# One Trainium2 core, attention and two expert layers: store order, a held weight queue, split tables and five digit places

## The chip, the cores and the metric

One core of a Trainium2 chip runs one launch of the kernel. Its engines run side by side, each with a queue worked off strictly in order, and meet at semaphores: TensorE (PE, with its weight loads PEld), VectorE (DVE), ScalarE (ACT), GpSimd (POOL) and SyncE (SP), which here only issues DMAs. The metric is the device time of the launch in microseconds. Lower is better.

## The reference

```python
# q, k, v: (4, 8, 576, 64)
q_d, k_d, v_d = means of q, k, v over 4 neighbouring rows          # 144 rows
out_up = repeat(softmax(q_d @ k_d.T / 8) @ v_d, 4)
out_local = softmax(where(|i - j| < 4, q @ k.T / 8, -1e9)) @ v
x = (out_up + out_local) as (2304, 512)
# experts: E = 8, cap = 288; w_gate (512, 8), w1 (8, 512, 1024), w2 (8, 1024, 512)
logits = x @ w_gate
for idx in argsort(-logits.flatten()):                             # greedy, best logit first
    tok, e = idx // 8, idx % 8
    if assigned[tok] < 0 and counts[e] < cap: assigned[tok] = e; counts[e] += 1
out[mask_e] = relu(x[mask_e] @ w1[e]) @ w2[e]
# last layer: w_in (512, 2048), w_out (2048, 512), alpha (2048)
h = out @ w_in
result = (max(h, 0) + alpha * min(h, 0)) @ w_out
```

## The kernel before, in words

**Attention.** Four batches; each is ten items, four pairs of heads for the pooled part and six blocks of 96 rows for the local part. `AttentionPlan` writes one list of steps, and every engine walks it. For a local block TensorE multiplies, `pe_flip_x` turns the sum back, and ScalarE copies it into one of two buffers `xs` (L580); SyncE stores that buffer to the tensor `x_rows` in DRAM (`store_x`, L221). Copy j waits until the store of j - 2 has landed. SyncE's order is written out by hand in `sync` (L229 to L257): per batch the windows of v of the next batch (six DMAs, L216), then q and k of the batch after the next in two halves of heads (`load_next_qk`, twelve DMAs each, L202), the stores, and the pooled v between them. A half of q and k waits until TensorE has turned the last block of the batch before it, since the buffers are shared.

**The route.** The experts are served in the order in which they fill. Before pass k the kernel finds the expert that fills next, its 288 tokens and its threshold. Each token's best logit becomes a 32-bit key, cut into digit places (`DIGIT_BITS`, six of them). At each place VectorE builds a table: for every token (128 partitions x 18) and every digit value, whether the token's digit is at least this value (`at_least`, L1221 and L1226; its width is 18 x radix). TensorE sums it over the tokens with 18 small products against `choice` (L980), VectorE compares with the room left (`reached`, L1233), one product with ones spreads the answer (L983), VectorE reduces it (L1225) and goes on to the next place. These are pieces 0 to 2 x LEVELS - 1, even ones the tables, odd ones the answers. Behind them come the fullest expert, the ranks, a one-hot table of slots in two halves (L1288) and the ids (L994, L1296), by which GpSimd gathers x in three indirect DMAs (L1548).

**The first route** has nothing beside it but weights: after each table piece VectorE makes the low part of one weight unit (`dve_weights`, L1411, `DVE_UNIT`); a unit is 128 x 512, copied by ScalarE as the high part (L1482) from one of eight slots of `raw`. SyncE refills a slot once its low part is made (`wait_low`), in the order `FIRST_UNITS`.

**The passes.** Pass k works on expert k's tokens: a first half of 10 steps (w1 and w2) and a second half of 18 (w_in and w_out). In step s of the second half TensorE does `pe_third(s)` (12 products of 256 columns) and `pe_fourth(s - 2)` (6 of 512). VectorE does `dve_third(s)` (`neg` L1331 and `act` L1333) and the low part of step s - 1 (`dve_third_low`, L1339), on which `pe_fourth(s - 1)` waits; ScalarE makes the high part between them (L1513). Pass 3 and pass 7 have 384 columns and three blocks. In passes 0 to 6 the route of the next pass is woven in by hand: `PLACES` numbers the half steps (place 0 to 15 are in the first half, place 16 is step 0 of the second, place 17 its step 1, from place 18 on two per step), and `ROUTE` lists the pieces with the number of places after which TensorE takes each. VectorE does a piece behind the `dve_third` and `dve_third_low` of its step. In pass 0 it also makes the low parts of the resident weights w_in and w_out, one per step (`lows_in_second`).

```python
for s in range(SECOND):
    if s < FC2:
        dve_third(e, k, s)
    if 1 <= s < FC2:
        dve_third_low(e, k, s - 1)
    ...
    routing(2 * (FIRST + s))
```

## Time and profile before

| what | us |
|---|---|
| median of 3 runs (919.12, 927.25, 928.58) | 927.25 |
| the profiled execution | 923.29 |
| its span, first to last instruction | 921.3 |
| TensorE, VectorE, ScalarE busy | 848.4, 625.3, 328.1 |
| mean granted TensorE clock | 0.964 |

The span is the time between the first and the last instruction on the core; the execution's own time is 2 us longer. Attention ends near 205 us, the first gather near 243, pass 0 runs from 245 to 329, passes 1 and 2 take 78 us each, pass 3 takes 100, passes 4 to 6 take 78 each, and pass 7 ends the kernel. TensorE's clock is granted as a share of full speed: 1.0 is 2.4 GHz, 0.5 is 1.2 GHz. Below, a row of a timeline is start and length in us, engine, line, operation, output <- input with shapes, and in brackets how long the engine had been idle and what ended that.

### The profile page before, as it was taken

What the parts mean: (1) busy time and instruction counts of PE and PEld (TensorE: products, weight loads), DVE (VectorE), ACT (ScalarE), POOL (GpSimd) and SP (SyncE); (2) the same over time, 40 slices, a digit from 0 to 9 for tenths busy, and PEclk for the clock granted to TensorE, in tenths of its full rate; (3) what the DMA queues carried; (4) which work ended last, traced back from release to release, by engine and by line L of the source; (5) the groups of instructions that cost most, each with busy time, mean ns of one, the idle gap of its engine ahead of it and who ended that gap; (6) DMA issues with size and microseconds to landing.
All of it is one profiled execution on the core that took longest, in us unless ns stands there. A gap on an engine that the chain in (4) does not pass through costs nothing.

```text
span 921.3 us, 19252 instructions
## 1 busy us (share of the span) xinstructions
PE 848.4 (92%) x7220; PEld 754.7 (82%) x7220; DVE 625.3 (68%) x1706; ACT 328.1 (36%) x1041; POOL 145.5 (16%) x186
## 2 busy tenths in 40 slices
PE   7979989872499999999999999999999999999996
PEld 6667768661498889899889988998898899899895
DVE  5474859458678976786796657667867866875432
ACT  2756777732254142133124211431341142143111
POOL 5652736320100110020011001100200110010001
PEclk9998999985599999999999999999999999999999
DMA  7676471014563340231043003301320430340000
GB/s 167 153 165 165 101 175 48 25 53 122 154 206 95 107 129 1 79 118 43 1 142 100 1 5 113 126 1 49 118 71 1 124 115 1 92 130 20 1 1 34
DMA packets 122676, 77.27 MB, mean 84 GB/s; under 512 B 64280, under 2 KB 105240, under 8 KB 122584
## 3 DMA queue, kind: packets, MB, share of 16 engines
q1 hardware_dynamic: 119416, 65.83, 25.9%
q0 software_dynamic: 3168, 10.23, 3.6%
q8 instruction: 57, 0.93, 0.4%
q14 instruction: 35, 0.29, 0.1%
HBM read 66.59 MB, written 9.44 MB: 83 GB/s over the span
## 4 chain that ended last, share of the span: by engine, by line
PE 70%; DVE 14%; ACT 6%; issue 3%; SPq 3%; DMA 2%; POOL 0%; DVEq 0%; ACTq 0%; POOLq 0%
PE banks L959 19%; PE banks L960 18%; PE banks L961 18%; ACT prob L547 5%; SPq L202 3%; DVE onehot L1288 2%; PE banks L980 2%; PE banks L964 1%; DVE neg L1331 1%; PE banks L965 1%; PE banks L283 1%; PE banks L379 1%; PE banks L968 1%; DMA x_rows<-xs 1%; PE banks L1009 1%
## 5 line engine op out<-in xcount | busy, mean ns | idle before, releaser
L1513 ACT CAST hid<-act 128x256 fp32r<-128x256 f32 (+1 forms) x128 | 55.6, 434 | 333.8 <-DVE act L1333 333.8
L959 PE MATMUL banks<-xy,win 128*128 128x256 f32 (+1 forms) x448 | 136.7, 305 | 2.2 <-DVE act L1333 2.2
L961 PE MATMUL banks<-xy,win 128*128 128x256 f32 (+1 forms) x448 | 132.6, 296 | 0.0
L960 PE MATMUL banks<-xy,win 128*128 128x256 f32 (+1 forms) x448 | 132.5, 296 | 0.0
L1331 DVE TENSOR_SCALAR neg<-banks,alph 128x256 f32<-128x256 f32 (+1 forms) x128 | 66.2, 517 | 90.1 <-PE banks L961 76.5
L959 PE MATMUL banks<-wout,hid 128*128 128x512 f32 x288 | 115.9, 403 | 1.2 <-DVE hid L1339 1.2
L960 PE MATMUL banks<-wout,hid 128*128 128x512 f32 x288 | 113.5, 394 | 0.0
L961 PE MATMUL banks<-wout,hid 128*128 128x512 f32 x288 | 112.8, 392 | 0.0
L1548 POOL DMA_INDIRECT rows<-x_rows,id_new x24 | 23.8, 991 | 499.3 <-DVE id_new L1296 494.5
L547 ACT ACTIVATE prob<-banks,nbias 96x102 f32<-96x102 f32 (+1 forms) x256 | 85.9, 350 | 16.4 <-DVE nbias L467 9.9
L959 PEld LDWEIGHTS banks<-xy,win 128*128 128x128 f32 x448 | 85.1, 190 | 5.8 <-DVE act L1333 3.1
L960 PEld LDWEIGHTS banks<-xy,win 128*128 128x128 f32 x448 | 85.1, 190 | 2.5
L961 PEld LDWEIGHTS banks<-xy,win 128*128 128x128 f32 x448 | 85.0, 190 | 0.0
L959 PE MATMUL banks<-hid,w2s 128*128 128x288 f32 x256 | 77.8, 304 | 0.0
L960 PE MATMUL banks<-hid,w2s 128*128 128x288 f32 x256 | 75.3, 294 | 0.0
L961 PE MATMUL banks<-hid,w2s 128*128 128x288 f32 x256 | 75.3, 294 | 0.0
L609 POOL TENSOR_TENSOR prob<-prob,inverse 96x408 f32<-96x408 f32 (+1 forms) x80 | 61.2, 785 | 87.4 <-DVE inverse L481 87.4
L1411 DVE TENSOR_TENSOR w2s<-raw,w2s 128x512 fp32r<-128x512 f32 x64 | 44.1, 690 | 40.2 <-ACT w2s L1482 40.2
L959 PE MATMUL banks<-xy,w1s 128*128 128x288 f32 x224 | 68.5, 306 | 1.2 <-DVE w1s L1411 0.9
L960 PE MATMUL banks<-xy,w1s 128*128 128x288 f32 x224 | 66.6, 297 | 0.0
L961 PE MATMUL banks<-xy,w1s 128*128 128x288 f32 x224 | 66.5, 297 | 0.0
L961 PEld LDWEIGHTS banks<-wout,hid 128*128 128x128 f32 x288 | 54.1, 188 | 12.2
(207 smaller groups left out, 1863.3 us busy)
## 6 DMA issues: line engine op xcount, KB each, us to landing
raw<-in_moe_w SPq DMA_DIRECT2D x128, 256.0 KB, 3.7
qn<-in_q SPq DMA_DIRECT2D x48, 96.0 KB, 2.4
kn<-in_k SPq DMA_DIRECT2D x48, 96.0 KB, 2.4
vn<-in_v SPq DMA_DIRECT2D x8, 576.0 KB
x_rows<-xs SPq DMA_DIRECT2D x24, 192.0 KB, 2.3
raw<-in_moe_w_in SPq DMA_DIRECT2D x16, 256.0 KB, 3.7
raw<-in_moe_w_out SPq DMA_DIRECT2D x16, 256.0 KB, 3.7
vw<-in_v SPq DMA_DIRECT2D x16, 204.0 KB
```

What stands on the lines that cost most here:

```text
L202: e.dma_start(dst[:, r, heads], src[b, heads, r * T:(r + 1) * T].rearrange("h p d -> p h d")).then_inc(qk_in[half], 16)
L547: last = nc.scalar.activation(prob[0:rows, ring, at * width:(at + 1) * width], pS[u % 2][0:rows, g, n * width:(n + 1) * width], ACT.Exp, b ...
L609: nc.gpsimd.tensor_tensor(p, p, inv.unsqueeze(2).to_broadcast([rows, heads, width]), ALU.mult).then_inc(normed, 1)
L959: nc.tensor.matmul(out_ap, a_hi, b_hi, start=start, stop=False)
L960: nc.tensor.matmul(out_ap, a_lo, b_hi, start=False, stop=False)
L961: return nc.tensor.matmul(out_ap, a_hi, b_lo, start=False, stop=stop)
L980: last = nc.tensor.matmul(pR[:, COUNTED:COUNTED + E], flat_onehot[:, t * radix:t * radix + T], choice[:, t, :], start=(t == 0), stop=(t == ...
L1288: ins = v.tensor_tensor(onehot[:, h], bc(slot[:, h], 2, half), bc(f["slot_at"][:], 1, half), ALU.is_equal)
L1331: v.tensor_scalar(neg[:, 0:n], pH[j % 2][:, 0:n], 0.0, alph[:, j:j + 1], ALU.min, ALU.mult).then_inc(neg_made, 1)
L1411: v.tensor_tensor(unit_dst(n, resident, 1), raw[:, raw_slot(k, n)[0], :], unit_dst(n, resident, 0).bitcast(F32), ALU.subtract).then_inc(lo ...
L1513: nc.scalar.copy(hid[:, (FC + j) % 3, 0, 0:CHUNK[k]], act[:, j % 2, 0:CHUNK[k]]).then_inc(h_hi, 1)
L1548: nc.gpsimd.indirect_dma_start(out=rows[0:n, j, :], out_offset=None, in_=x_dram, in_offset=bass.IndirectOffsetOnAxis(ap=id_new[0:n, j:j + ...
```

## The change

The key is cut into five digit places of 6, 6, 6, 7 and 7 bits instead of six of 5, 5, 5, 5, 6 and 6. Each comparison table is written in two halves of nine tokens, and TensorE may begin its sums on the first. The count rows move to the last partitions, with a 64-column lead of zeros in front of the table. In `ROUTE` a table piece now has four places where it had three, and the two one-hot halves stand two places apart. The resident low parts of pass 0 are spread by the list `IN_SECOND`. In the first route a table's weight units are five instead of six, and SyncE waits for the first gather to land before unit 13. In batches 0 and 1 the stores of x are issued between the q and the k part of a load.

```diff
@@ -12,7 +12,7 @@
 MASKED = -1e30
-DIGIT_BITS = [5, 5, 5, 5, 6, 6]
+DIGIT_BITS = [6, 6, 6, 7, 7]
 EPS = 1e-9
@@ -194,10 +194,10 @@
 
-    def load_qk(e, b, half):
+    def load_qk(e, b, half, part=None):
 
         heads = slice(half * H // 2, (half + 1) * H // 2)
-        for dst, src in ((qn, q), (kn, k)):
+        for dst, src in ((qn, q), (kn, k)) if part is None else (((qn, q), (kn, k))[part],):
             for r in range(R):
@@ -220,11 +220,11 @@
 
-    def load_next_qk(e, b, half):
+    def load_next_qk(e, b, half, part=None):
 
...
             e.wait_ge(flipped, PLAN.flipped("qk", b - 1, (1, HP // 2 * (half + 1) - 1, 1)))
-            load_qk(e, b, half)
+            load_qk(e, b, half, part)
 
@@ -242,12 +242,19 @@
                 load_windows(e, b + 1)
-            load_next_qk(e, b + 2, 0)
-            for j in range(2):
-                store_x(e, b, j)
-            load_next_qk(e, b + 2, 1)
-            for j in range(2, 4):
-                store_x(e, b, j)
+            if b == 0:
+                store_x(e, b, 0)
+                load_next_qk(e, b + 2, 0, 0)
+                store_x(e, b, 1)
+                load_next_qk(e, b + 2, 0, 1)
+            else:
+                load_next_qk(e, b + 2, 0)
+                store_x(e, b, 0)
+                store_x(e, b, 1)
+            store_x(e, b, 2)
+            load_next_qk(e, b + 2, 1, 0)
+            store_x(e, b, 3)
+            load_next_qk(e, b + 2, 1, 1)
             if b + 2 < B:
@@ -667,8 +674,8 @@
     g.iota(f["first_wins"][:], pattern=[[-1, E]], base=E, channel_multiplier=0, allow_small_or_imprecise_dtypes=True).then_inc(made, 1)
-    g.iota(f["row_at"][:, 0:2, :], pattern=[[0, 2], [0, E]], base=0, channel_multiplier=1, allow_small_or_imprecise_dtypes=True).then_inc(made, 1)
-    g.iota(f["row_at"][:, 2, :], pattern=[[0, E]], base=1, channel_multiplier=1, allow_small_or_imprecise_dtypes=True).then_inc(made, 1)
+    g.iota(f["row_at"][:, 0:2, :], pattern=[[0, 2], [0, E]], base=(1 << DIGIT_BITS[-1]) - T, channel_multiplier=1, allow_small_or_imprecise_dtypes=True).then_inc(made, 1)
+    g.iota(f["row_at"][:, 2, :], pattern=[[0, E]], base=(1 << DIGIT_BITS[-1]) - T + 1, channel_multiplier=1, allow_small_or_imprecise_dtypes=True).then_inc(made, 1)
     n, tiles, at, cut_at = 8, NT * T // TILE // B, 0, 0
@@ -745,7 +752,7 @@
     ids = sb("ids", [T, NT, JT, 2], BF16)
-    onehot = sb("onehot", [T, NT, SLOTS], BF16)
+    onehot_all = sb("onehot", [T, T - min(1 << bits for bits in DIGIT_BITS) + NT * SLOTS], BF16)
     id_f = sb("id_f", [SLOTS, JT], F32)
@@ -809,9 +816,11 @@
      tie, crossed, home, counted, counts, masked, need, room, penalty, fullest, junk, chosen, closed, expert_i, need1, marks, upto,
-     ranks, take, rank, mem, past, slot, behind, second, third, in_tile, ids, onehot, id_f, id_new, id_now, id_left, raw, alph) = early
-    flat_onehot = onehot[:].rearrange("p t m -> p (t m)")
-    at_least = [flat_onehot[:, 0:NT * j].rearrange("p (t j) -> p t j", t=NT) for j in RADIX]
+     ranks, take, rank, mem, past, slot, behind, second, third, in_tile, ids, onehot_all, id_f, id_new, id_now, id_left, raw, alph) = early
+    AHEAD_OF = T - min(RADIX)
+    onehot = onehot_all[:, AHEAD_OF:AHEAD_OF + NT * SLOTS].rearrange("p (t m) -> p t m", t=NT)
+    at_least = [onehot_all[:, AHEAD_OF:AHEAD_OF + NT * j].rearrange("p (t j) -> p t j", t=NT) for j in RADIX]
+    KINDS = sorted(set(RADIX))
 
@@ -878,8 +887,8 @@
     for i in range(1, 2 * LEVELS):
-        ROUTE.append((i, 0, 2 if i % 2 else 3))
-    ROUTE += [(2 * LEVELS, 0, 2), (2 * LEVELS + 1, 0, 2), (2 * LEVELS + 2, 0, 1), (2 * LEVELS + 2, 1, 1),
+        ROUTE.append((i, 0, 2 if i % 2 else 4))
+    ROUTE += [(2 * LEVELS, 0, 2), (2 * LEVELS + 1, 0, 2), (2 * LEVELS + 2, 0, 1), (2 * LEVELS + 2, 1, 2),
               (2 * LEVELS + 2, 2, 2), (PIECES, 0, 1)]
@@ -903,6 +912,8 @@
 
+    IN_SECOND = [0, 1, 2, 2, 1, 1, 2, 1, 1, 1, 0, 0, 1, 1, 0, 0, 0, 0]
+
     def lows_in_first(k, s):
@@ -910,7 +921,8 @@
 
-        at = [(None, SOON + FC + s - 1)] if k == 0 and s >= 1 and SOON + FC + s - 1 < RES else []
+        first = SOON + FC + sum(IN_SECOND[:s])
+        at = [(None, n) for n in range(first, first + IN_SECOND[s])] if k == 0 else []
         return at + ([(k + 1, s - (FC2 - AHEAD))] if k < E - 1 and FC2 - AHEAD <= s < FC2 else [])
@@ -969,18 +981,21 @@
 
-        if i == PIECES - 1:
-            e.wait_ge(half_matched, k + 1)
+        if i == PIECES - 1 or (i < 2 * LEVELS and i % 2 == 0):
+            e.wait_ge(half_matched, k * (LEVELS + 1) + min(i // 2, LEVELS) + 1)
         else:
...
                 for t in range(NT):
-                    last = nc.tensor.matmul(pR[:, COUNTED:COUNTED + E], flat_onehot[:, t * radix:t * radix + T], choice[:, t, :],
+                    if t == NT // 2:
+                        e.wait_ge(asked, k * PIECES + i + 1)
+                    to = AHEAD_OF + (t + 1) * radix
+                    last = nc.tensor.matmul(pR[:, COUNTED:COUNTED + E], onehot_all[:, to - T:to], choice[:, t, :],
                                             start=(t == 0), stop=(t == NT - 1))
             else:
-                last = nc.tensor.matmul(pR[:, REACHED:REACHED + E], f["ones"][:], reached[:, int(radix == J), :], start=True, stop=True)
+                last = nc.tensor.matmul(pR[:, REACHED:REACHED + E], f["ones"][:], reached[:, KINDS.index(radix), :], start=True, stop=True)
         elif i == 2 * LEVELS:
@@ -1216,34 +1231,39 @@
             if i % 2 == 0:
-                each = [T, NT, radix]
+                each = [T, NT // 2, radix]
                 if l == 0:
-                    ask(v.tensor_tensor(at_least[0], bc(digits[:, 0, :], 2, each), bc(f["digit_at"][:, 0:radix], 1, each), ALU.is_ge))
+                    for h in (slice(0, NT // 2), slice(NT // 2, NT)):
+                        ins = v.tensor_tensor(at_least[0][:, h], bc(digits[:, 0, h], 2, each), bc(f["digit_at"][:, 0:radix], 1, each), ALU.is_ge)
+                        ins.then_inc(half_matched if h.start == 0 else asked, 1)
                     do(v.tensor_tensor(wide[:, 1, :], digits[:, 0, :], digits[:, 1, :], ALU.add))
...
                     do(v.tensor_reduce(reach[:], pR[:, REACHED:REACHED + E], AX.X, ALU.max))
-                    ask(v.scalar_tensor_tensor(at_least[l], bc(f["digit_part"][radix][:], 1, each), reach[:],
-                                               bc(wide[:, l % 2, :], 2, each), ALU.add, ALU.is_le))
+                    for h in (slice(0, NT // 2), slice(NT // 2, NT)):
+                        ins = v.scalar_tensor_tensor(at_least[l][:, h], bc(f["digit_part"][radix][:], 1, each), reach[:],
+                                                     bc(wide[:, l % 2, h], 2, each), ALU.add, ALU.is_le)
+                        ins.then_inc(half_matched if h.start == 0 else asked, 1)
                     do(v.tensor_scalar(here[:], wide[:, l % 2, :], reach[:], float(radix), ALU.subtract, ALU.mult))
...
             else:
-                enough = reached[0:radix, int(radix == J), :]
-                ins = v.tensor_tensor(enough, pR[0:radix, COUNTED:COUNTED + E], room[0:radix, :], ALU.is_ge)
+                of = slice(T - radix, T)
+                enough = reached[of, KINDS.index(radix), :]
+                ins = v.tensor_tensor(enough, pR[of, COUNTED:COUNTED + E], room[of, :], ALU.is_ge)
                 if l < LEVELS - 1:
...
                     do(ins, wait=False)
-                    ask(v.tensor_copy(counted[0:radix, :], pR[0:radix, COUNTED:COUNTED + E]))
+                    ask(v.tensor_copy(counted[of, :], pR[of, COUNTED:COUNTED + E]))
                     e.wait_ge(asked, k * PIECES + i + 1)
-                    do(v.tensor_copy(counts[0:radix, 0, :], counted[0:radix, :]), wait=False)
-                    do(v.tensor_tensor(counts[0:radix, 2, :], enough, f["first_wins"][0:radix, :], ALU.mult))
-                    do(v.tensor_tensor(counts[0:radix, 1, :], counted[0:radix, :], counts[0:radix, 0, :], ALU.subtract))
+                    do(v.tensor_copy(counts[of, 0, :], counted[of, :]), wait=False)
+                    do(v.tensor_tensor(counts[of, 2, :], enough, f["first_wins"][of, :], ALU.mult))
+                    do(v.tensor_tensor(counts[of, 1, :], counted[of, :], counts[of, 0, :], ALU.subtract))
         elif i == 2 * LEVELS:
-            rows_of = RADIX[LEVELS - 1]
+            of = slice(T - RADIX[LEVELS - 1], T)
             do(v.tensor_reduce(reach[:], pR[:, REACHED:REACHED + E], AX.X, ALU.max))
-            ask(v.scalar_tensor_tensor(masked[0:rows_of], f["row_at"][0:rows_of], reach[0:rows_of, :], counts[0:rows_of],
+            ask(v.scalar_tensor_tensor(masked[of], f["row_at"][of], reach[of, :], counts[of],
                                        ALU.is_equal, ALU.mult))
@@ -1415,7 +1435,7 @@
         v.memset(masked[:], 0.0).then_inc(begun, 1)
-        v.memset(flat_onehot[:, 0:(NT - 1) * J + T], 0.0).then_inc(begun, 1)
+        v.memset(onehot_all[:, 0:AHEAD_OF], 0.0).then_inc(begun, 1)
         v.memset(free[:], 1.0).then_inc(begun, 1)
@@ -1613,7 +1633,10 @@
         x = None
-        for k, n in FIRST_UNITS:
+        for turn, (k, n) in enumerate(FIRST_UNITS):
+            if turn == RAW + len(DVE_UNIT):
+                for j in range(JT):
+                    e.wait_ge(x_in[j], 16)
             if k is None:
```

## Rows read from the trace of the kernel before

**Rows 1.** The page, part 4: the chain that ended last, by engine.

```profile
PE 70%; DVE 14%; ACT 6%; issue 3%; SPq 3%; DMA 2%; POOL 0%; DVEq 0%; ACTq 0%; POOLq 0%
```

**Rows 2.** Stretches: busy PE, PEld, DVE, ACT, POOL; granted clock, DMA.

```profile
329.00:407.00 78.00, 77.26 (x630) 71.01 (x629) 58.00 (x171) 22.29 (x50) 5.38 (x5) 1.00 0.23 71
```

**Rows 3.** Timeline of ScalarE, attention (start, us, what, idle before).

```profile
69.46 0.58 ACT L580 COPY xs<-banks 96x512 f32<-96x512 f32 x1 [7.81 <-DMA x_rows<-xs]
...
83.25 0.61 ACT L580 COPY xs<-banks 96x512 f32<-96x512 f32 x1
...
124.00 0.58 ACT L580 COPY xs<-banks 96x512 f32<-96x512 f32 x1 [3.43 <-DMA x_rows<-xs]
...
155.44 0.58 ACT L580 COPY xs<-banks 96x512 f32<-96x512 f32 x1 [0.31 <-PE banks L391]
...
167.00 0.58 ACT L580 COPY xs<-banks 96x512 f32<-96x512 f32 x1
```

**Rows 4.** The chain in order of time: start us, us, what.

```profile
67.00 2.38 DMA x_rows<-xs
...
236.26 7.04 DMA rows<-x_rows,id_new
```

**Rows 5.** Timeline of SyncE's queue, batch 0.

```profile
59.92 3.69 SPq L202 DMA_DIRECT2D qn<-in_q  x6
```

**Rows 6.** Timeline of TensorE, batch 0.

```profile
62.15 0.64 PE L391 MATMUL banks<-ident,xT 128*96 128x128 f32 x4 [0.51 <-DVE qT L444]
...
70.09 0.74 PE L283 MATMUL banks<-ident,kn 96*128 96x96 f32 x3 [5.24 <-ACT xs L580]
```

**Rows 7.** Timeline of VectorE in the first route.

```profile
210.48 0.69 DVE L1411 TENSOR_TENSOR win<-raw,win 128x512 fp32r<-128x512 f32 x1 [1.52 <-ACT win L1482]
...
214.29 0.82 DVE L1226 SCALAR_TENSOR_TENSOR onehot<-digit_part,reach,wide 128x576 bf16<-128x576 f32 x1
...
216.75 0.82 DVE L1226 SCALAR_TENSOR_TENSOR onehot<-digit_part,reach,wide 128x576 bf16<-128x576 f32 x1
```

**Rows 8.** Timeline of VectorE, pass 1, start of the second half.

```profile
359.81 0.48 DVE L1331 TENSOR_SCALAR neg<-banks,alph 128x256 f32<-128x256 f32 x1 [0.83 <-PE banks L968]
...
360.86 0.48 DVE L1331 TENSOR_SCALAR neg<-banks,alph 128x256 f32<-128x256 f32 x1
...
361.73 0.41 DVE L1339 TENSOR_TENSOR hid<-act,hid 128x256 fp32r<-128x256 f32 x1
...
363.96 0.17 DVE L1225 TENSOR_REDUCE reach<-banks 128x1 f32<-128x8 f32 x1
364.16 1.42 DVE L1226 SCALAR_TENSOR_TENSOR onehot<-digit_part,reach,wide 128x1152 bf16<-128x1152 f32 x1
365.50 0.23 DVE L1228 TENSOR_SCALAR here<-wide,reach 128x18 f32<-128x18 f32 x1
...
365.98 0.48 DVE L1331 TENSOR_SCALAR neg<-banks,alph 128x256 f32<-128x256 f32 x1
```

**Rows 9.** One line of code: the gather, issue to landing.

```profile
DMA to landing us min/median/max: 3.1/3.5/5.8
```

**Rows 10.** Timeline of GpSimd, then TensorE, around the first gather.

```profile
234.75 1.21 POOL L1548 DMA_INDIRECT rows<-x_rows,id_new  x1 [40.57 <-DVE id_new L1296]
...
245.47 0.58 PE L964 MATMUL banks<-xy,w1s 128*128 128x288 f32 x1 [0.45 <-ACT xy L1489]
```

**Rows 11.** Timeline of TensorE, pass 1, start of the second half.

```profile
360.81 0.38 PE L959 MATMUL banks<-xy,win 128*128 128x256 f32 x1 [0.21 <-DVE act L1333]
...
362.34 0.40 PE L959 MATMUL banks<-wout,hid 128*128 128x512 f32 x1
```

**Rows 12.** Stretches: the granted clock, as in rows 2.

```profile
66.00:68.00 2.00, 0.00 (x0) 0.00 (x0) 0.00 (x0) 0.00 (x0) 0.00 (x0) 0.76 0.78 179
72.00:74.00 2.00, 2.00 (x13) 1.77 (x13) 1.50 (x4) 0.72 (x5) 0.00 (x0) 0.53 0.78 179
914.00:918.00 4.00, 0.00 (x0) 0.00 (x0) 0.00 (x0) 0.00 (x0) 1.25 (x2) 0.87 0.35 133
```

More of the change, by code:

```diff
@@ L717, in early_buffers @@
     wide = sb("wide", [T, 2, NT], F32)
-    reached = sb("reached", [T, 2, E], BF16)
+    reached = sb("reached", [T, len(set(DIGIT_BITS)), E], BF16)
     reach = sb("reach", [T, 1], F32)
@@ L756, in early_buffers @@
             tie, crossed, home, counted, counts, masked, need, room, penalty, fullest, junk, chosen, closed, expert_i, need1, marks, upto,
-            ranks, take, rank, mem, past, slot, behind, second, third, in_tile, ids, onehot, id_f, id_new, id_now, id_left, raw, alph)
+            ranks, take, rank, mem, past, slot, behind, second, third, in_tile, ids, onehot_all, id_f, id_new, id_now, id_left, raw, alph)
 def experts(nc, logits, w1, w2, w_in, w_out, alpha, x_dram, out, ident, f, early, consts_made, n_consts, TILE, SLOTS, psum, sem, sb, over, logits_known):
@@ L922, in experts @@
     assert len(BY_DVE) == len(set(BY_DVE)) == RES + E * UNITS
-    assert len(FIRST_UNITS) == RES + UNITS and RES - SOON <= FC + FC2
+    assert len(FIRST_UNITS) == RES + UNITS and RES - SOON == FC + sum(IN_SECOND) and len(IN_SECOND) == SECOND
     def turn_of(k, n):
```

## The prediction

> **What bounds the kernel now.** I read the chain of waits first, then the stretches by stage. Seven tenths of the chain are TensorE [rows 1]. In an expert pass it is nearly all of it: 78.0 us with TensorE busy 77.3 and VectorE busy 58.0 [rows 2]. So in the passes a change pays only if it takes matmuls away or ends a wait of TensorE, and costs as soon as VectorE is late at one place, whatever its average says. The other stages hang on other things. In attention the timeline of ScalarE's copies into `xs` shows one that sat idle 7.81 us until a store of x landed [rows 3]. The chain also holds that store and, before pass 0, a gather of 7.04 us [rows 4]; between them VectorE's route is the work.
>
> **Stores dealt out, batch 0.** SyncE is in order. It is through with the window loads at 59.92, then issues twelve q and k loads, and only then, at 67.00, the first store, which lands 2.38 us later [rows 4, 5]. ScalarE's third copy needs the buffer of that store and starts at 69.46 [rows 3]. Its input was ready at 62.15 + 0.64 = 62.79 [rows 6]. With the store issued at 59.96 the buffer is free at about 62.4, or 1 us later if the window loads are still draining; the copy starts at about 63.0. That is 6.4 us. The next three copies took 83.25 - 69.46 = 13.8 us here and 167.00 - 155.44 = 11.6 us in batch 2, where no store is late [rows 3]. Their stores are now issued behind half a load each: six loads take 3.7 us [rows 5], so store 1 leaves at about 64.0 and lands at 66.4 for a copy due at 67; store 2 leaves at 67.5, lands at 69.9, is due at 71; store 3 lands at about 73.4, is due at 74.5. They just hold, so another 2.2 us: -8.6 in all. What I move back is q and k of batch 2, by one or two issues; they are used a batch later. Bounds: -5 (each due time missed by about a microsecond) and -9.5.
>
> **Stores, batch 1.** The same for store 2, which today stands behind both halves of the last load. One copy waits 3.43 us for it, at 124.00 [rows 3]. Behind such a wait ScalarE makes up a part, since its next inputs lie ready, so I take 0.8 of the 3.4 off: -2.6. Bounds 0 and -3.4.
>
> **The first route (VectorE alone on the path).** A table for 64 digits takes 1.33 us from its start to the next start (364.16 to 365.50), 0.09 less than its own 1.42; one for 32 digits 0.82, so 0.73 [rows 7, 8]. In two halves 64 digits cost 2 x 0.73 = 1.46, and 128 digits 2 x 1.33 = 2.66. A whole level with 32 digits, its weight unit included, takes 216.75 - 214.29 = 2.46 [rows 7]. Five levels stand behind the first table: 3 x 2.46 + 2 x (2.46 + 0.60) = 13.5. Now four do: 2 x (2.46 + 0.73) + 2 x (2.46 + 1.93) = 15.2. The first table lies before a wait for weights of 1.52 us [rows 7] and is free in either form. TensorE's sums are hidden behind the unit today, so the halves gain nothing here. +1.7, less one small operation of preparation: +1.6. Bounds 0 (if the halves let TensorE answer sooner than I think) and +2.5.
>
> **Loads held off the first gather.** The second of three gathers took 7.04 us from its issue, with weight loads beside it; the median of all is 3.5 [rows 4, 9]. The first is issued at 234.75, the others 1.3 us apart, so alone they land 3.5, 4.8 and 6.1 us after it, instead of the 8.6 of today (236.26 + 7.04 - 234.75) [rows 4, 10]. VectorE must by then have done one weight unit more, of 0.6 (0.69 in rows 7): seven of them, then three parts of preparation, some seven operations of 0.3; started 0.6 before the issue it frees the first x tile at about +6.6 (an estimate from these). Three transposes and one copy behind that, 1.3 us, the first matmul of pass 0 comes at +7.9, today at 245.47 - 234.75 = +10.7 [rows 10]: -2.8. In exchange the held loads start at +6.1. SyncE is the queue that waits, and behind the wait stand w2 of step 0 and all later units; ScalarE wants the first of them some 5 us after the hold ends, by the sums above and the order of its copies, and the gather beside it landed in 3.5, so I charge nothing. Bounds: -3.5 and +4, the latter if DMA starves ScalarE in the first steps.
>
> **The passes: the large table has no cover.** This is the term that decides. Radix 128 stands at levels 3 and 4. By the new lengths (2, then 2 and 4 in turn) piece 6, the level-3 table, falls on place 16, which is step 0 of the second half, directly behind `dve_third(0)`. Before, piece 6 was a 32-digit table and stood before that half. In pass 1 VectorE starts `neg` of step 0 at 359.81; the pair of step 1 starts at 360.86 and the low part of step 0 at 361.73, so a pair takes 0.87 [rows 8]. Now the piece comes between: 359.81 + 0.87 = 360.68; the piece is the 2.02 of 363.96 to 365.98, a 64-digit one, and 1.33 for the second half, 3.35, to 364.03; pair of step 1 to 364.90; low part, 0.41, to 365.31. TensorE needs that low part for the first product of `pe_fourth(0)`, which starts at 362.34 today [rows 11] and would wait until 365.4: 3.05 us. It has nothing else to do: its queue is in order, and `pe_third(2)` is already behind it. The two halves don't help, since both stand before the pair of step 1. The table at level 4 (step 4) is in cover: one microsecond or more is left at each product behind it, by the same sums, because the lag of two steps is filled by then.
>
> Against it stands the level that goes. Its 18 small products at this place fill today a wait (`pe_third(2)` at 360.81 has waited for the act of step 0 behind them) [rows 11], so they are free already; the sets before and after are as many as before. One product with `ones` less is 0.1. The one-hot halves in different steps help by as much as the larger part ahead of them costs; I take 0. So about +3.0 in each of the seven passes that route: +21. In pass 0 the resident weights are moved to steps with less beside them, which pays for the second large table there and no more. Bounds: 0 and +24 (the whole piece each time).
>
> **The clock.** A gap of 5.24 us ended at 70.09 [rows 6], so it began at 64.85; the granted clock stood at 0.76 in 66 to 68, so it fell at 67.0, 2.2 us into the gap, from 2.4 to 1.2 GHz; it came back in 72 to 74 (0.53), at 73.9 [rows 12]. That is 3.8 us of work at half rate, 1.9 lost. At the end TensorE is idle before 914 and the clock holds until about 917, at least 3.0 us [rows 12]. A stall of 3.05 lies between the two, so I let the clock fall in half of seven: 3.5 x 1.9 = +6.7. Bounds 0 and +13. If it falls in no stall the time is 932, if in every one 945. The Trainium skill, TensorE: Matmul & The Clock Gate, Part 1, says that the slow level is the default and that it is time spent active, not a number of matmuls, that lifts it. By that rule a gap costs more than its own length once it is long enough; the trace at 67.0 agrees, with its 1.9 us.
>
> **Sum.** -8.6 - 2.6 + 1.6 - 2.8 + 21 + 6.7 = +15.3 on the profiled execution's 923.29 us (its span is 921.3): 938.6. The median of the runs, 927.25, lies 4 us above the profiled one, so the middle of both bases is 940, which I forecast.
>
> **Rivals.**
> 1. The clock holds in (nearly) all stalls: +8.6, 932 to 936. For it: the 3.0 us at the end without a fall. Against: 67.0. Chance 0.2.
> 2. The other side: the large table is hidden. VectorE has 20 us free in a pass [rows 2], and the new preparation of steps may use them. The mechanism is `pe_fourth(0)`'s wait for the low part of step 0; it decides from the point where the piece is longer than 362.34 - (360.68 + 0.87 + 0.41 + 0.1) = 0.3 us. If I misplace it (the piece runs before `dve_third(0)`, or behind the pair of step 1), nothing stalls, the clock holds, and 938.6 - 27.7 = 911 is left. Against: the order in `dve_pass` and the places list. Chance 0.15.
> 3. The stores don't hold their due times: each is still about 2 us late, attention gives 4 instead of 11.2: 947. For: landing was 2.4 us behind full queues, and my margins are under 1.2 us. Chance 0.1.
> 4. The hold starves pass 0, +4 instead of -2.8: 947. Chance 0.05.
> 5. My forecast, chance 0.5.
>
> **How the numbers follow.** Under 918 is faster by over 1%, above 936.5 slower by over 1% of 927.25; 1% is about what a measurement of this kernel can tell from no change. Rival 2 alone gives faster: 0.15. Rival 1 and a tenth of my own case (0.05) fall within 1%: 0.25. The rest is slower: 0.6. The range is 926 to 954: it leaves out rival 2 and a tail. My own case alone spans 933 to 950.
>
> **What would show it.** Right: a wait of TensorE for `hid` L1339 of about 3 us once in each of passes 0 to 6, behind two 128x1152 tables; passes of some 81 us; a clock below 1.00 in some of them, right behind that wait; no wait of ScalarE for x_rows in attention, which ends near 194 instead of 205; the third gather landing 6 us after the first issue. Wrong: passes of 78 us or less, then rival 2; copies into `xs` still waiting over 1 us, rival 3; ScalarE waiting for `raw` in the first steps of pass 0, rival 4.

## The result, and the profile after

The changed kernel took 941.52 us (median of 4 runs, 940.92 to 948.53), the kernel before beside it 926.99; the ratio is 1.019, with a 95% interval of 1.012 to 1.027. It is slower, by 1.2 to 2.7%, and the forecast of 940 is off by 1.5 us. The profiled execution took 940.93 us, its span is 939.2, which is 17.9 more than before.

| stretch | before, us | after, us | difference | forecast |
|---|---|---|---|---|
| start to the last copy into `xs` | 202.81 | 192.53 | -10.3 | -11.2 |
| from there to the first gather's issue | 31.94 | 33.97 | +2.0 | +1.6 |
| from there to the first product of pass 0 | 10.72 | 7.83 | -2.9 | -2.8 |
| pass 0 | 83.64 | 86.24 | +2.6 | |
| passes 1 to 6, each | 78.03 to 78.16, pass 3 99.58 | 82.43 to 82.67, pass 3 103.65 | +4.1 to +4.6 | |
| passes 0 to 6 | 573.65 | 602.74 | +29.1 | +27.7 |
| pass 7 to the end | 102.2 | 102.1 | 0 | 0 |

First VectorE in pass 1, at the start of the second half, after (start us, us, engine, line, operation; x2 is two operations merged). It answers to rows 8.

```profile
351.07 0.48 DVE L1351 TENSOR_SCALAR neg<-banks,alph 128x256 f32<-128x256 f32 x1 [1.18 <-PE banks L980]
351.59 0.42 DVE L1353 SCALAR_TENSOR_TENSOR act<-banks,neg 128x256 f32<-128x256 f32 x1
351.93 0.16 DVE L1242 TENSOR_REDUCE reach<-banks 128x1 f32<-128x8 f32 x1
352.13 2.75 DVE L1244 SCALAR_TENSOR_TENSOR onehot<-digit_part,reach,wide 128x1152 bf16<-128x1152 f32 x2
354.79 0.23 DVE L1247 TENSOR_SCALAR here<-wide,reach 128x18 f32<-128x18 f32 x1
355.05 0.18 DVE L1249 TENSOR_TENSOR wide<-here,digits 128x18 f32<-128x18 f32 x1
355.27 0.48 DVE L1351 TENSOR_SCALAR neg<-banks,alph 128x256 f32<-128x256 f32 x1
355.79 0.43 DVE L1353 SCALAR_TENSOR_TENSOR act<-banks,neg 128x256 f32<-128x256 f32 x1
356.13 0.41 DVE L1359 TENSOR_TENSOR hid<-act,hid 128x256 fp32r<-128x256 f32 x1
```

The two halves of the 128-digit table stand between the pair of step 0 and the pair of step 1. The piece lasts 355.27 - 351.93 = 3.34 us (forecast 3.35), and the low part of step 0 starts 356.13 - 351.07 = 5.06 us behind `neg`, where it was 361.73 - 359.81 = 1.92 [rows 8]. TensorE in the same place, answering to rows 11:

```profile
352.07 0.38 PE L971 MATMUL banks<-xy,win 128*128 128x256 f32 x1 [0.55 <-DVE act L1353]
...
356.60 0.52 PE L971 MATMUL banks<-wout,hid 128*128 128x512 f32 x1 [2.83 <-DVE hid L1359]
356.94 0.61 PE L972 MATMUL banks<-wout,hid 128*128 128x512 f32 x1
357.35 0.63 PE L973 MATMUL banks<-wout,hid 128*128 128x512 f32 x1
```

TensorE finishes `pe_third(2)` and then stands still for 2.83 us. Counted from `neg` of step 0, the first product of `pe_fourth(0)` starts 356.60 - 351.07 = 5.53 us later, where it was 362.34 - 359.81 = 2.53 [rows 8, 11]: it is 3.00 us late. The products behind it take 0.61 to 0.63 us each, where the same ones took 0.40 [rows 11]. The stretches say why (columns as in rows 2):

```profile
320.57:403.23 82.66, 78.63 (x611) 72.48 (x610) 61.19 (x170) 22.38 (x50) 5.33 (x5) 0.98 0.22 67
356.00:358.00 2.00, 1.40 (x4) 1.17 (x5) 1.70 (x5) 0.81 (x2) 0.00 (x0) 0.73 0.00 0
358.00:360.00 2.00, 2.00 (x8) 1.71 (x8) 0.00 (x0) 0.00 (x0) 0.00 (x0) 0.50 0.00 0
360.00:362.00 2.00, 2.00 (x29) 1.92 (x29) 0.69 (x2) 0.00 (x0) 0.00 (x0) 0.91 0.00 0
```

The granted clock went to half, 1.2 GHz, behind the stall and came back at about 360.3. Over the whole pass (first row) TensorE is idle for 4.0 us instead of 0.7 [rows 2] and is also busy 1.4 us longer, with 611 products instead of 630 in the trace. It went this way in all seven passes of this execution: the granted clock is 0.98 in each of passes 1 to 6 where it was 1.00, and about 0.5 at the bottom of each. The stall is 2.83 or 2.84 us in five of them, 3.07 in pass 0 and 2.55 in the wider pass 3. The view of waits has the stall as the longest total of TensorE, weight loads and products apart:

```profile
PEld banks L971 <- DVE hid L1359: 27.6, 16, 3.3
PE banks L971 <- DVE hid L1359: 24.1, 13, 3.1
```

(total us, times, longest.) In attention, ScalarE's copies into `xs` in batch 0 answer to the first of rows 3, and SyncE's queue to rows 5:

```profile
63.04 0.58 ACT L587 COPY xs<-banks 96x512 f32<-96x512 f32 x1 [1.84 <-DMA x_rows<-xs]
66.76 0.58 ACT L587 COPY xs<-banks 96x512 f32<-96x512 f32 x1 [0.22 <-PE banks L398]
72.10 0.58 ACT L587 COPY xs<-banks 96x512 f32<-96x512 f32 x1 [1.27 <-DMA x_rows<-xs]
75.69 0.58 ACT L587 COPY xs<-banks 96x512 f32<-96x512 f32 x1 [0.98 <-DMA x_rows<-xs]
```

```profile
59.48 1.12 SPq L221 DMA_DIRECT2D x_rows<-xs  x1
60.65 3.14 SPq L202 DMA_DIRECT2D qn<-in_q  x6
63.83 0.48 SPq L221 DMA_DIRECT2D x_rows<-xs  x1
64.35 4.91 SPq L202 DMA_DIRECT2D kn<-in_k  x6
69.31 0.47 SPq L221 DMA_DIRECT2D x_rows<-xs  x1
```

The third copy starts at 63.04 (forecast 63.0, before 69.46). The fifth and sixth still wait 1.27 and 0.98 us for a store, since six of the loads ahead of store 2 held SyncE for 4.91 us, not the 3.7 I took from rows 5. That is about the 1.0 us by which batch 0 gave less: its sixth copy comes 83.25 - 75.69 = 7.6 us earlier [rows 3], not 8.6. Batch 1 gave 3.3, for its wait is gone, and batch 2 took 0.5 of it back.

### The profile page after: what moved, and what is told of

Same layout as the page of the kernel before. It is cut to its first block, busy times and chain, and to the rows that moved or that the text cites. A ratio compares the mean times of both kernels' runs of the same rounds, so it can differ in the third digit from the quotient of the medians.

```text
span 939.2 us, 18937 instructions
## 1 busy us (share of the span) xinstructions
PE 852.6 (91%) x7068; PEld 760.2 (81%) x7068; DVE 650.7 (69%) x1697; ACT 327.7 (35%) x1041; POOL 145.7 (16%) x186
## 4 chain that ended last, share of the span: by engine, by line
PE 72%; DVE 15%; ACT 5%; issue 4%; SPq 1%; DMA 1%; POOL 0%; DVEq 0%; ACTq 0%; POOLq 0%
PE banks L971 20%; PE banks L972 18%; PE banks L973 18%; ACT prob L554 4%; DVE onehot L1244 3%; DVE neg L1351 2%; PE banks L995 2%; PE banks L386 2%; SPq L202 1%; PE banks L290 1%; PE banks L976 1%; PE banks L398 1%; PE banks L977 1%; DVE hid L1359 1%; PE banks L1024 1%
## 5 line engine op out<-in xcount | busy, mean ns | idle before, releaser
L971 PE MATMUL banks<-wout,hid 128*128 128x512 f32 x288 | 121.9, 423 | 24.2 <-DVE hid L1359 24.1
L972 PE MATMUL banks<-wout,hid 128*128 128x512 f32 x288 | 116.0, 403 | 0.0
L973 PE MATMUL banks<-wout,hid 128*128 128x512 f32 x288 | 115.8, 402 | 0.0
L971 PEld LDWEIGHTS banks<-xy,win 128*128 128x128 f32 x448 | 87.2, 195 | 10.8 <-DVE act L1353 6.3
L972 PEld LDWEIGHTS banks<-xy,win 128*128 128x128 f32 x448 | 87.0, 194 | 4.3
L973 PEld LDWEIGHTS banks<-xy,win 128*128 128x128 f32 x448 | 86.7, 194 | 0.0
L971 PEld LDWEIGHTS banks<-wout,hid 128*128 128x128 f32 x288 | 55.5, 193 | 35.6 <-DVE hid L1359 27.6
L1244 DVE SCALAR_TENSOR_TENSOR onehot<-digit_part,reach,wide 128x576 bf16<-128x576 f32 (+1 forms) x64 | 68.7, 1115 | 1.1
L971 PE MATMUL banks<-xy,w1s 128*128 128x288 f32 x224 | 66.9, 299 | 1.3 <-DVE w1s L1431 0.9
L972 PE MATMUL banks<-xy,w1s 128*128 128x288 f32 x224 | 66.0, 294 | 0.0
L973 PEld LDWEIGHTS banks<-wout,hid 128*128 128x128 f32 x288 | 55.6, 193 | 12.7
```

What stands on the lines that cost most here:

```text
L971: nc.tensor.matmul(out_ap, a_hi, b_hi, start=start, stop=False)
L972: nc.tensor.matmul(out_ap, a_lo, b_hi, start=False, stop=False)
L973: return nc.tensor.matmul(out_ap, a_hi, b_lo, start=False, stop=stop)
L1244: ins = v.scalar_tensor_tensor(at_least[l][:, h], bc(f["digit_part"][radix][:], 1, each), reach[:], bc(wide[:, l % 2, h], 2, each), ALU.ad ...
```

## The experiments

Unless said otherwise each ratio is to the kernel before, run beside it on the same chip.

**The digits with their places undone.** `a_old_digits` has the six old places. The weight units of the first route and the unit ahead of which SyncE waits are counted from them, so they are six and 14 again.

```diff
-DIGIT_BITS = [6, 6, 6, 7, 7]
+DIGIT_BITS = [5, 5, 5, 5, 6, 6]
...
-        ROUTE.append((i, 0, 2 if i % 2 else 4))
+        ROUTE.append((i, 0, 2 if i % 2 else 3))
-    ROUTE += [(2 * LEVELS, 0, 2), (2 * LEVELS + 1, 0, 2), (2 * LEVELS + 2, 0, 1), (2 * LEVELS + 2, 1, 2),
+    ROUTE += [(2 * LEVELS, 0, 2), (2 * LEVELS + 1, 0, 2), (2 * LEVELS + 2, 0, 1), (2 * LEVELS + 2, 1, 1),
```

> The changed kernel with the old digits (5, 5, 5, 5, 6, 6) and the old lengths of the places (3 for a table, 1 for the first half of the one-hot); stores, hold, half tables and the list for pass 0 stay. My theory: all that the passes lost (29.1 us from the first matmul of pass 0 to that of pass 7) comes from the 128-digit table at step 0 of the second half, so passes of 78.1 us come back, and the first route loses its 2.0 us as well: 941.5 - 29.1 - 2.0 = 910 to 914 us. Rival one, the half tables and their extra waits cost something in every pass: passes over 79 us, 918 us or more. Rival two, the new spread of pass 0 carries it: pass 0 stays above 85 us.

Measured: 913.17 us, ratio 0.987 (0.985 to 0.989). Passes 1 to 6 are 78.0 to 78.1 us long (pass 3 99.7), pass 0 82.6. All of the loss in the passes belongs to the digits with their places; the halves, the spread of pass 0, the stores and the hold cost nothing there. The first route didn't follow: 31.1 us from the first copy of the logits to the ids, against 29.7 before and 31.7 after. So most of the 2.0 us, by these figures 1.4, doesn't come from the digits.

**The table moved behind step 1, and behind step 2.** To the changed kernel, `b_behind_step1` and, with 4 for 3, `b_behind_step2`:

```diff
-        ROUTE.append((i, 0, 2 if i % 2 else 4))
+        ROUTE.append((i, 0, 3 if i == 5 else 2 if i % 2 else 4))
```

> The changed kernel, with one place more ahead of piece 6, so that the level-3 table stands in step 1 of the second half, behind the pair of step 1 and the low part of step 0. My theory (only the order on VectorE makes the stall): the low part of step 0 ends at about +2.1 us after neg of step 0 and TensorE goes straight on, but the low part of step 1 then stands behind the table; by the rows of the changed kernel it ends 1.2 us after TensorE wants it. Stall 1.0 to 1.5 us in each pass, too short for the clock to fall: passes of 79.2 to 79.8, 941.5 - 7 x 3.1 = about 920 us. Rival (it is the size of the tables, wherever they stand, since VectorE has twice the elements to do): passes stay at 82 to 83, about 940 us.

> The same with two places more: the level-3 table stands in step 2 of the second half, behind the pair of step 2 and the low part of step 1. My theory: the lag of two steps is filled by then, TensorE waits 0.4 us or less for the low part of step 2, the clock holds: passes of 78.0 to 78.6, and 941.5 - 29 + 0 to 3 = 912 to 916 us. Rival (size of the tables, not their place): about 940 us. Rival two (the later places push the ids of the next pass and its gather past the end of the pass): a new wait of TensorE for x_in at the pass ends, over 920 us.

Measured: 922.07 us, ratio 0.997 (0.994 to 0.999), with passes of 79.6 to 79.8; and 913.89 us, ratio 0.987 (0.986 to 0.989), with passes of 78.5 to 78.7 (passes 1, 2 and 4 to 6 in both; pass 3 is 99.7 and 99.4). All digits and all table elements are still there, only the place differs, so it is the place. Behind step 1 the low part of step 1 is the late one, as expected; TensorE and VectorE of `b_behind_step1`, pass 1:

```profile
359.27 0.50 PE L971 MATMUL banks<-wout,hid 128*128 128x512 f32 x1 [1.39 <-DVE hid L1359]
```

```profile
354.80 2.75 DVE L1244 SCALAR_TENSOR_TENSOR onehot<-digit_part,reach,wide 128x1152 bf16<-128x1152 f32 x2
...
357.94 0.48 DVE L1351 TENSOR_SCALAR neg<-banks,alph 128x256 f32<-128x256 f32 x1
358.46 0.42 DVE L1353 SCALAR_TENSOR_TENSOR act<-banks,neg 128x256 f32<-128x256 f32 x1
358.80 0.41 DVE L1359 TENSOR_TENSOR hid<-act,hid 128x256 fp32r<-128x256 f32 x1
```

A stall of 1.39 us (1.2 worked out beforehand) costs 1.6 in the pass, and a stall of 2.83 cost 4.4 in the changed kernel; what goes beyond the longer stall should be the clock, which the next run tests. Behind this shorter stall the clock stayed whole:

```profile
357.85:359.85 2.00, 0.61 (x4) 0.49 (x4) 1.90 (x6) 0.40 (x1) 0.00 (x0) 1.00 0.00 0
```

**The stall filled with work that is thrown away.** `c_fill`:

```diff
+            if more and s == DELAY:
+                for _ in range(40):
+                    nc.tensor.matmul(pX[0][:, 0:128], f["ones"][:], f["ones"][:], start=True, stop=True)
             if s >= DELAY and (more or s < SECOND - 2):
                 pe_fourth(e, k, s - DELAY)
```

> The changed kernel with 40 products of 128x128 (ones by ones, into a bank that nobody reads then) on TensorE between the third product of step 2 and the fourth of step 0, where it waits for the low part: they fill about 2.1 us of the 2.8 us stall with work that is thrown away. The stall itself stays as long. Theory: the granted clock falls behind the stall because TensorE is idle in it, and that costs 1.4 to 1.6 us in each pass beside the stall; with the stall filled it holds, passes come to about 81.1 us, in all 941.5 - 7 x 1.4 = about 932 us. Rival: the clock has nothing to do with it and the passes are long by the stall alone: 941 us, or longer by what the products cost.

Measured: 934.09 us, ratio 1.009 (1.007 to 1.010). Passes 1, 2 and 4 to 6 are 81.0 to 81.1 long; from the first product of pass 1 to that of pass 7 it is 507.4 us against 516.5, so 1.5 a pass. The stretch around the old stall in pass 1 reads:

```profile
350.84:368.84 18.00, 16.87 (x154) 15.42 (x153) 12.46 (x30) 2.42 (x6) 0.00 (x0) 1.00 0.01 1
```

Nothing but idleness was taken out of the place, no work was saved, and it gained: that shows the clock as a cause of its own, a third of what each of these passes lost. The Trainium skill (TensorE: Matmul & The Clock Gate, Part 1) puts the warm-up down to time and not to a number of matmuls, and the clock to how busy the engine was; this run fits the second, since products of no use kept the clock. Pass 0 gained nothing (86.20 against 86.24). There a second stall of 1.92 us follows 67 us into the pass, where a low part stands behind a resident one and the first one-hot half. In this run it is there that the clock fell, as the stretches of `c_fill` show:

```profile
302.00:304.00 2.00, 0.33 (x1) 0.30 (x2) 1.97 (x5) 0.40 (x1) 0.00 (x0) 1.00 0.59 159
304.00:306.00 2.00, 2.00 (x19) 1.31 (x18) 1.97 (x4) 0.23 (x1) 0.00 (x0) 0.67 0.00 0
306.00:308.00 2.00, 2.00 (x20) 2.00 (x18) 0.50 (x4) 0.18 (x1) 0.70 (x1) 0.50 0.00 0
```

In the changed kernel a stall at the same place, of 1.93 us, left the clock at 1.00. So up to here stalls of 1.4 kept the clock (five passes of `b_behind_step1`; its stall of 2.01 in pass 0 kept it too), those of 2.5 to 3.1 lost it in all seven passes of the changed kernel, and one of 1.9 went either way. `g_digits_only`, below, changes the upper end of this.

**One part of the change at a time, on the kernel before.** `d_stores_only` has the new order in SyncE's loop alone, `e_hold_only` the wait alone, `f_stores_and_hold` both, `g_digits_only` everything but these two. The hold is

```diff
-        for k, n in FIRST_UNITS:
+        for turn, (k, n) in enumerate(FIRST_UNITS):
+            if turn == RAW + 5:
+                for j in range(JT):
+                    e.wait_ge(x_in[j], 16)
```

> The kernel before with only the stores of x dealt out between the q and the k loads. Theory: attention ends 10 us earlier (the profiled kernels of before and after differ by 10.3 at the last copy into xs) and nothing behind it gives that back, so 10 us less than before, ratio 0.989. Rival: the first gather and the weight loads beside it now meet the stores or other loads and give back a part: a ratio of 0.993 or more.

> The kernel before with only the wait of SyncE for the first gather ahead of unit 13. Theory: the first product of pass 0 comes 7.8 us after the first gather is issued instead of 10.7, and pass 0 is not starved: 2.9 us less than before, ratio 0.997. Rival: the units that are held come late in pass 0, and what the gather wins is lost there: pass 0 longer than 83.6 by some 3 us, ratio 1.000 or more.

> The kernel before with the stores dealt out and the hold, and with its own digits and whole tables. Theory: both gains add up, 10.3 + 2.9 = 13.2 us less than before, about 912 to 914. Against a_old_digits, which has the half tables and the count rows on the last partitions beside that, the first route is 1.4 us shorter (29.7 instead of 31.1 us from the first copy of the logits to the ids), so it is 1 to 1.5 us faster than 913.2. Rival: the halves let TensorE begin sooner and are worth something in the passes: then it is as slow as a_old_digits or slower.

> The changed kernel with the old order of the stores and without the hold, so digits, half tables, places and the list for pass 0 alone. Theory: the parts are independent, so it takes all of the loss and none of the gain: 29 us in the passes and 2 in the first route, 925.4 + 31 = 956 us, ratio 1.033. Rival (the list for pass 0 or the five weight units in the route only work with the hold or without it): off by more than 3 us from the sum of the other parts.

| kernel | us | ratio (95%) | less than before, us |
|---|---|---|---|
| d_stores_only | 913.93 | 0.988 (0.985 to 0.992) | 11.3 |
| e_hold_only | 920.91 | 0.997 (0.994 to 0.999) | 4.3 |
| f_stores_and_hold | 910.30 | 0.984 (0.982 to 0.987) | 14.9 |
| g_digits_only | 953.67 | 1.034 (1.030 to 1.037) | -28.5 |

The parts are independent within what can be measured: 11.3 + 4.3 = 15.6 against 14.9 together, and 28.5 - 14.9 = 13.6 against the 14.5 of the whole change (941.52 - 926.99).

`g_digits_only` is 2 us faster than expected, and its trace, of its fastest execution (948.18 us), says more on the clock. It has the same stall in each pass (3.08 us in pass 0, 2.83 or 2.84 in passes 1, 2 and 4 to 6, 2.55 in pass 3), but the clock fell in five of the seven only. TensorE of this run in pass 4, then the stretches behind the stalls of passes 1, 4 and 5:

```profile
635.54 0.50 PE L964 MATMUL banks<-wout,hid 128*128 128x512 f32 x1 [2.84 <-DVE hid L1352]
635.87 0.39 PE L965 MATMUL banks<-wout,hid 128*128 128x512 f32 x1
```

```profile
368.00:370.00 2.00, 2.00 (x8) 1.71 (x8) 0.00 (x0) 0.08 (x1) 0.00 (x0) 0.50 0.00 0
636.00:638.00 2.00, 2.00 (x15) 1.78 (x14) 0.67 (x2) 0.41 (x1) 0.00 (x0) 1.00 0.00 0
717.00:719.00 2.00, 2.00 (x12) 1.74 (x13) 0.91 (x3) 0.41 (x1) 0.00 (x0) 1.00 0.00 0
```

Passes 4 and 5, in which the clock held, took 81.12 us each; passes 1, 2 and 6, in which it fell, 82.5 to 82.6. So behind one and the same stall the clock is worth 1.4 to 1.5 us, much as `c_fill` had it (81.0 to 81.1 with the clock held), the stall alone costs 3.0, and a stall of this length doesn't always cost the clock: over the two traces it fell behind 12 of 14. What decides between them no run here tried.

The hold alone works as worked out: gather issued at 243.36, first product of pass 0 at 250.88, 7.5 us, and pass 0 then takes 83.0, so no unit comes late. Its times spread from 917 to 931; the profiled execution came to its last copy into `xs` at 211.44, 8.6 us later than before, and that is attention, which the hold doesn't touch.

**Where the first route lost, and a version with a free table.** `i_rows_last` is `a_old_digits` with each table in one operation; `h_first_64` is `f_stores_and_hold` with `DIGIT_BITS = [6, 5, 5, 5, 5, 6]`; `f_again` is `f_stores_and_hold` beside them.

> The kernel of a_old_digits with each comparison table in one operation again, the count rows still on the last partitions. It splits the 1.3 us that its first route is longer than that of f_stores_and_hold (31.1 against 29.8 from logits to ids). Theory: the halves cost 0.13 us in each table on the path, and the upper partitions cost the rest, since the comparison into reached starts 0.73 us after the weight operation ahead of it where its rows begin at partition 64 or 96, and 0.61 where they begin at 0. So about 30.4 us here, halfway, and 0.6 us faster than a_old_digits in all. Rival: the halves are all of it: 29.8 us and 0.61 between the two starts.

> The kernel before with the stores dealt out, the hold, and the same six digit places in another order: 6, 5, 5, 5, 5, 6 bits. The first table of a route is made while VectorE would wait for a weight anyway (1.5 us in the first route), so a 64-digit table is free there, and one 64-digit table (0.60 us more than one of 32) goes from a place where it is on the path. Theory: the first route from logits to ids takes 29.8 - 0.6 = 29.2 us, passes stay at 78.1, in all 0.6 us less than f_stores_and_hold, near the edge of what can be measured. Rival: in the passes the first table stands ahead of the first low part of a pass and makes TensorE wait there: passes over 78.5, 3 us or more slower.

> The same kernel as f_stores_and_hold, beside the two above on one chip: 910 us again, and a ratio of 0.984 to the kernel before. It gives what h_first_64 and i_rows_last are compared with.

Measured: 911.59, 910.12 and 912.63 us; ratios 0.984, 0.983 and 0.985, with intervals of 0.003 to 0.004 on either side that don't tell them apart. The traces do. From the first weight operation of VectorE in the route to the ids (so without the wait for a load ahead of it) it took 23.18 us before and in both runs of `f_stores_and_hold`, 24.02 in `i_rows_last`, 24.69 in `a_old_digits`, 24.95 in the changed kernel and 22.58 in `h_first_64`. So in the old digits the halves cost 0.67 (five tables of 0.13) and the count rows on the last partitions 0.84, and going to five digits adds 0.26. Counted from the logits, as the expectation for `i_rows_last` had it, its route took 31.2 us and not 30.4: VectorE waited 2.20 us for its first weight, where it was 1.34 in `a_old_digits`. This wait, 0.6 to 2.2 us over all kernels here, blurs every figure that is counted from the logits. VectorE of `i_rows_last`, then of `f_again`:

```profile
204.27 0.69 DVE L1429 TENSOR_TENSOR wout<-raw,wout 128x512 fp32r<-128x512 f32 x1
204.99 0.17 DVE L1251 TENSOR_TENSOR reached<-banks,room 32x8 bf16<-32x8 f32 x1
```

```profile
203.44 0.69 DVE L1418 TENSOR_TENSOR wout<-raw,wout 128x512 fp32r<-128x512 f32 x1
204.05 0.15 DVE L1240 TENSOR_TENSOR reached<-banks,room 32x8 bf16<-32x8 f32 x1
```

The comparison of the counts starts 0.72 us behind the start of the weight operation on partitions 96 to 127, and 0.61 on 0 to 31. `h_first_64` has its 0.60 us less in this stretch and its passes stay at 78.1, but its whole route is only 0.1 to 0.3 shorter (29.5 from logits to ids, where 29.2 was expected, against 29.6 and 29.8 in the two runs of `f_stores_and_hold`), since VectorE got to its first weight operation 6.95 us behind the first copy of the logits and not 6.4 to 6.6; whether that is its longer first table or a load that came late was not separated. In the total it is no gain that can be measured.

## Why the prediction was right

- **The large table has no cover.** Right, and it decided. The place (step 0 of the second half), the waiting product (`pe_fourth(0)`), the late operation (the low part of step 0) and the piece's length (3.34 against 3.35) came as worked out; the waiting product was 3.00 us late in pass 1, for 3.05. The trace shows 2.83 of it as idle time (2.55 in pass 3, 3.07 in pass 0), since the last product ahead is counted to its modelled end. `pe_third(2)` starts 1.00 us behind `neg` as before; it waits longer for the act of step 0 (0.55 us, before 0.21 [rows 11]) because the small products that filled this place are gone, and that costs nothing. `a_old_digits` and the two moved tables show that it was place and not volume, so rival 2 stood on the right condition and fell only on where the piece stands.
- **The table at level 4 is in cover.** Right: it stands at 366.03 in pass 1 and no stall follows it.
- **The clock.** The mechanism was right, the count wrong. I let it fall in half of seven stalls, at 1.9 us each, +6.7. It fell in all seven of the changed kernel's trace and in five of seven in that of `g_digits_only`, whose stalls are the same: 12 of 14. A fall cost 1.4 to 1.6 us and not 1.9; filling the stall gave back 1.5 a pass in passes 1 to 6, 9.1 in all, and nothing in pass 0. So the two parts of the term were each off, one too low and one too high, and partly made up for each other; its bounds, 0 and 13, held it. One stretch of 3.0 us without a fall, at the end of the kernel [rows 12], and one gap with a fall were too little to tell half from nearly all. That the clock can hold behind such a stall was right.
- **The passes in sum.** +29.1 against 21 + 6.7 = 27.7; pass 0 lost 2.6 us and the others 4.1 to 4.6. Pass 0 has a second stall, of 1.93 us, that the prediction didn't have; yet with the old digits the same spread of the resident weights made it 82.6 long, 1.1 shorter than before, so the large tables cost it 3.7.
- **Stores.** -10.3 against -11.2. The step that was off is "they just hold": the loads ahead of store 2 took SyncE 4.91 us and not 3.7, and two copies waited 1.3 and 1.0 us. Such waits over 1 us were the sign of rival 3, whose mechanism came in these two copies, at half its 2 us; it didn't decide. Nor did it come every time: in `d_stores_only` and `c_fill`, with the same order, neither of the two copies waited so long. Attention differs between executions: the last copy into `xs` came at 200.4, 202.8 and 211.4 in the three traces with the old order and at 192.5 to 196.8 in the ten with the new one. That the order gains is clear from this; that one pair of traces comes within 1 us of the forecast is in part luck.
- **First route.** +2.0 against +1.6, and the working behind it was less good than the number. The halves were priced right (0.13 each). What failed is that I took the new place of the count rows for free: with the old digits it costs 0.84 us, of it 0.11 or 0.12 at each of five comparisons and at the operation behind `masked`, and the rest in steps of 0.02 or less. In the changed kernel the two comparisons of 128 digits cover all 128 rows and start as early as before; those of 64 digits don't.
- **The hold.** -2.9 against -2.8, first product at +7.83 against +7.9; alone on the kernel before it gave 0.6 to 5.9 us, by its interval. Rival 4 didn't come: pass 0 with the hold alone took 83.0 us, before 83.6.
- **Rival 1** (the clock holds, 932 to 936) is what `c_fill` built in six of the seven passes, and it measured 934.
- **The total.** The sum was +15.3. The two profiled executions differ by 17.9 in their spans, the medians by 14.5, and single runs of the changed kernel lie up to 7.6 us apart. An error of 1.5 us is smaller than the sum and its base could promise.

So the change is two gains in the one-off stages, some 15 us together, and a loss of 29 us in a stage that comes seven times. `f_stores_and_hold`, at 910.3 us (ratio 0.984), keeps the gains and is the fastest version here beside `h_first_64`, from which it can't be told apart; with the new digits, `b_behind_step2` gets within 4 us of it by one number in a list. Five digits paid at none of the three places tried: at the best of them the passes are 78.6 against 78.1.

## What to carry to other kernels

An engine that is half idle over a stage still has places where one more microsecond is late: find the first product behind the place where an operation is put in, and compare the operation's length with the slack there, before counting elements. Fewer, larger steps on a side engine can be dearer than more and smaller ones, as here, where the first steps of a pipeline had no lag to draw on. And price a stall of TensorE at its length plus what a fallen clock may take behind it: here a stall of 2.8 us cost 3.0 with the clock held and 4.4 to 4.6 with the clock lost, and one of 1.4 us cost 1.6.

## What the runs showed of the hardware that was not expected

- A small operation of VectorE on partitions 64 to 127 or 96 to 127 did not start before the operation ahead of it had ended (0.72 us behind the start of one of 0.69), while the same one on partitions 0 to 31 started 0.08 us before that end (0.61). Seen at each comparison into `reached` that had no wait before the weight operation, in the seven kernels with that layout against six without; the one with all 128 partitions starts at 0.61 too. It seems to be the change of the first partition from one operation to the next and not the partition itself: `tie`, on all partitions, starts 0.28 us behind the start of `masked` where `masked` is on 64 to 127 (`a_old_digits`, `i_rows_last`) and 0.16 behind it where it is on 0 to 63 or on all. No run was made for this question alone.
- Stalls of one length at one place can lose the clock or keep it: 1.92 us in `c_fill` lost it and 1.93 in the changed kernel kept it, and in one execution of `g_digits_only` three stalls of 2.83 or 2.84 us lost it and two kept it. Between the passes with and without the fall lie 1.4 to 1.5 us in that execution.
- Six loads of the same size held SyncE for 3.09 to 4.91 us in one batch; so the time of an issue is not fixed.
